# Routing between attention and the experts: how the gate products are laid out, and in what order the top-two search, the one-hot pieces and the second token tile's turn come

**Profiler page.** One profiled execution on the slowest core, in us unless ns is written; L12 is line 12 of the kernel. 1 busy time (PEld: TensorE's weight loads), 2 busy tenths in 40 slices (PEclk: granted clock), 3 DMA queues, 4 the chain that ended last, 5 costly groups with the idle time before them and its releaser, 6 DMA issues.

```text
span 1150.0 us, 19490 instructions
## 1 busy us (share of the span) xinstructions
PE 1122.5 (98%) x6422; PEld 977.7 (85%) x6423; DVE 406.4 (35%) x706; ACT 289.4 (25%) x659; POOL 477.7 (42%) x331
## 2 busy tenths in 40 slices
PE   7999799999999999999999989999999999999998
PEld 6899677888888888888888879999999999999997
DVE  5888632222222222222222233432332323323322
ACT  5888111111111111211211222221121211211212
POOL 5875023588939394856958238320010200200000
PEclk9999899999999999999999999999999999999999
DMA  8988149777424343332434314020020200200000
GB/s 271 297 296 269 47 135 297 251 248 245 149 86 130 99 134 94 119 119 91 147 108 137 101 46 129 18 83 1 1 82 0 65 17 0 82 0 0 28 1 28
DMA packets 62881, 127.96 MB, mean 111 GB/s; under 512 B 11104, under 2 KB 22880, under 8 KB 62848
## 3 DMA queue, kind: packets, MB, share of 16 engines
q0 software_dynamic: 18128, 64.42, 18.9%
q1 hardware_dynamic: 32768, 41.34, 10.7%
q10 hardware_dynamic: 11952, 21.76, 5.5%
HBM read 94.16 MB, written 33.33 MB: 111 GB/s over the span
## 4 chain that ended last, share of the span: by engine, by line
PE 93%; DVE 3%; DMA 1%; ACT 1%; SPq 1%; issue 1%; ACTq 0%; DVEq 0%
PE bank L565 14%; PE bank L567 14%; PE bank L566 14%; PE bank L688 4%; PE bank L689 4%; PE bank L690 4%; PE wide L690 4%; PE wide L689 4%; PE wide L688 4%; PE wide L706 3%; PE wide L510 3%; PE wide L708 3%; PE wide L707 3%; PE wide L633 2%; PE bank L473 2%; PE wide L485 1%
## 5 line engine op out<-in xcount | busy, mean ns | idle before, releaser
L1141 POOL TENSOR_TENSOR wts<-stage,cfs 128x1024 fp32r<-128x1024 f32 x82 | 156.1, 1903 | 116.2 <-PE bank L567 106.5
L1143 POOL TENSOR_TENSOR wts<-stage,wts 128x1024 fp32r<-128x1024 f32 x82 | 197.2, 2405 | 6.4
L896 DVE TENSOR_TENSOR hid<-wide,hid 128x512 fp32r<-128x512 f32 x86 | 59.5, 692 | 260.1 <-ACT hid L1044 260.1
L565 PE MATMUL bank<-wts,hid 128*128 x344 | 139.3, 405 | 0.5 <-issue 0.5
L565 PE MATMUL bank<-wts,xin 128*128 x336 | 136.9, 407 | 2.0 <-DVE xin L890 1.5
L1222 POOL DMA_INDIRECT rest<-ysort,posi x36 | 35.0, 971 | 247.4 <-PE bank L671 237.7
L567 PE MATMUL bank<-wts,hid 128*128 x344 | 136.2, 396 | 0.0
L1044 ACT CAST hid<-wide 128x512 fp32r<-128x512 f32 x86 | 50.5, 588 | 337.6 <-PE wide L633 313.9
L566 PE MATMUL bank<-wts,hid 128*128 x344 | 135.2, 393 | 0.0
L567 PE MATMUL bank<-wts,xin 128*128 x336 | 132.4, 394 | 0.0
L566 PE MATMUL bank<-wts,xin 128*128 x336 | 131.7, 392 | 0.0
(11 more groups left out here) (144 smaller groups left out, 1880.3 us busy)
## 6 DMA issues: line engine op xcount, KB each, us to landing
stage<-wexp POOLq DMA_DIRECT2D x64, 512.0 KB, 4.1
ysort<-rest ACTq DMA_DIRECT2D x43, 256.0 KB, 2.0
xsort<-rest SPq DMA_DIRECT2D x40, 256.0 KB, 2.8
rest<-xsort ACTq DMA_DIRECT2D x40, 256.0 KB
stage<-wffn POOLq DMA_DIRECT2D x18, 512.0 KB, 4.1
arena<-vt SPq DMA_DIRECT2D x24, 260.0 KB, 4.7
arena<-kt SPq DMA_DIRECT2D x24, 256.0 KB, 3.7
arena<-qt SPq DMA_DIRECT2D x24, 192.0 KB, 4.7
```

What stands on the lines that cost most here:

```text
L565: pe.matmul(dst, lhs[:, 0, c, :], w_hi_at, start=first, stop=False)
L896: nc.vector.tensor_tensor(hT[:, 1, cs, :], wide[0][:, half, :].rearrange("p (c i) -> p c i", c=4), hT[:, 0, cs, :].bitcast(F32), ALU.subtr ...
L1141: nc.gpsimd.tensor_tensor(hi, stage[u][:], cvec(K_ONE, 1).to_broadcast([P, CH]), ALU.mult).then_inc(w_hi, 1)
L1143: nc.gpsimd.tensor_tensor(lo, stage[u][:], hi.bitcast(F32), ALU.subtract).then_inc(w_lo, 1)
```

**Old kernel.**

| | before |
|---|---|
| median of 3 runs (lowest to highest) | 1155.69 us (1155.17 to 1168.97) |
| the profiled execution's own time | 1151.83 us |
| its span | 1150.0 us |
| PE (TensorE) busy | 1122.5 us (98%) |
| DVE (VectorE) busy | 406.4 us (35%) |
| ACT (ScalarE) busy | 289.4 us (25%) |
| POOL (GpSimd) busy | 477.7 us (42%) |
| chain that ended last, by engine | PE 93%, DVE 3%, DMA 1%, ACT 1% |
| granted TensorE clock, 100 to 115 us | 1.00 |
| 115 to 125, 125 to 137, 137 to 147 us | 0.95, 0.90, 0.66 |
| 147 to 157, 157 to 200 us | 1.00, 1.00 |

**Task.**

```python
logits = x @ w_gate
noise_scale = np.log1p(np.exp(x @ w_noise))
noisy_logits = logits + noise_scale * noise
top2 = np.argpartition(-noisy_logits, 2, axis=1)[:, :2]
top2_l = np.take_along_axis(noisy_logits, top2, axis=1)
top2_l = top2_l - top2_l.max(-1, keepdims=True)
top2_w = np.exp(top2_l)
top2_w /= top2_w.sum(-1, keepdims=True) + 1e-09
out = np.zeros((N, D), dtype=np.float32)
for e in range(E):
    for k in range(2):
        mask = top2[:, k] == e
        if not mask.any():
            continue
        h = np.maximum(x[mask] @ w1[e], 0.0)
        out[mask] += top2_w[mask, k, None] * (h @ w2[e])
```

**Change tried.** There are four parts.

- For the last batch, the gate products of the two halves of the heads go to two column tiles of TensorE (output rows 0 to 15 and 32 to 47 of one bank) and no longer to two column ranges of the same 16 rows. They are copied into rows 0 to 15 and 32 to 47 of `turned`, and `to_rows` sums and turns both with a single product against two stacked 16x16 identities, where it had two products.
- The sums of the first 13 columns' logits (VectorE) and their softplus (ScalarE) move one pipeline step forward, and the whole top-two search is run once over columns 0 to 12 ahead of the wait for the last batch's logits, and once over columns 13 to 17 behind it. It was run once over all 18 columns behind the wait.
- The four pieces in which the one-hot table is made cover 4, 6, 4 and 4 columns, no longer 4, 5, 5 and 4.
- The first token tile's transposed copy stands in other columns of `xin`; the second tile is turned by TensorE between the two halves of the first tile's layer 1 and no longer behind it, and layer 1 of the second tile comes ahead of the turn of the first tile's second hidden half. ScalarE and VectorE follow the same order.

```diff
-        SLOT_PARTS = [(0, 4), (4, 9), (9, 14), (14, 18)]
+        SLOT_PARTS = [(0, 4), (4, 10), (10, 14), (14, 18)]
...
             def to_rows(lo, hi):
                 for k in range(lo, hi):
-                    for kind in range(2):
-                        mm = pe.matmul(bank[0][:, 16 * k:16 * k + 16], turned[:, kind, P * k:P * k + P], ident[0:16, 0:16],
-                                       start=(kind == 0), stop=(kind == 1))
+                    mm = pe.matmul(bank[0][:, 16 * k:16 * k + 16], turned[:, P * k:P * k + P], cfs[0:48, K_TWO:K_TWO + 16],
+                                   start=True, stop=True)
...
-                    for kind in range(2):
-                        for i in range(2):
-                            mm = pe.matmul(ps_l[0:16, kind * QT:(kind + 1) * QT], wgate[:, 2 * kind + i, :],
+                    for i in range(2):
+                        for kind in range(2):
+                            mm = pe.matmul(ps_l[32 * kind:32 * kind + 16, 0:QT], wgate[:, 2 * kind + i, :],
                                            xT_sb[:, 2 * kind + i, :], start=(i == 0), stop=(i == 1))
...
-            pe.wait_ge(r_members, 1)
+            pe.wait_ge(r_members, 2)
...
             def layer1_first():
...
                     mm.then_inc(m_h, 1)
+                    if j == 0:
+                        turn_x(1)
...
             layer1_first()
-            turn_x(1)
             turn_h(0, 0, first=True)
+            layer1(1)
             turn_h(0, 1, first=True)
-            expert_step(1)
+            slot = pe.value_load(tile_slot[0:1, 0:1], min_val=0, max_val=1)
+            layer2(0, 0, slot, first=True)
+            turn_h(1, 0)
+            turn_x(2)
+            layer2(0, 1, slot)
+            turn_h(1, 1)
...
+                if isinstance(t, int) and t == TILES:
+                    dve.wait_ge(l_in, 64)
+                    nc.vector.tensor_tensor(lp[:, 0:EARLY], lp[:, 0:EARLY], ld[:, 0:EARLY], ALU.add).then_inc(l_summed, 1)
+                    half = slice(0, LEAD)
+                    nc.vector.tensor_tensor(lp[half, EARLY], lp[half, EARLY], ld[half, EARLY], ALU.add).then_inc(l_summed, 1)
                 if exists(t - 1):
                     dve.wait_ge(pv, 2 * t)
...
+            def best_two(part):
+                n = part.stop - part.start
+                iota_e = cvec(K_RANK, E).unsqueeze(1).to_broadcast([P, n, E])
+                def wide_of(v):
+                    return v.unsqueeze(2).to_broadcast([P, n, E])
+                def pick(src, top, k):
+                    link(nc.vector.tensor_reduce(top, src, AX.X, ALU.max))
+                    link(nc.vector.tensor_tensor(eq[:, part], src, wide_of(top), ALU.is_equal))
+                    link(nc.vector.tensor_tensor(cand[:, part], eq[:, part], iota_e, ALU.mult))
+                    link(nc.vector.tensor_reduce(small[:, k, part], cand[:, part], AX.X, ALU.max))
+                link(nc.vector.tensor_tensor(nl[:, part], soft[:, part], noise_sb[:, part], ALU.mult))
+                link(nc.vector.tensor_tensor(nl[:, part], nl[:, part], lp[:, part, 0:E], ALU.add))
+                pick(nl[:, part], small[:, 0, part], 1)
+                link(nc.vector.tensor_tensor(oh1[:, part], cand[:, part], wide_of(small[:, 1, part]), ALU.is_equal))
+                link(nc.vector.scalar_tensor_tensor(out=nl2[:, part], in0=oh1[:, part], scalar=-3.0e38, in1=nl[:, part],
+                                                    op0=ALU.mult, op1=ALU.add))
+                pick(nl2[:, part], small[:, 2, part], 3)
+                nc.vector.tensor_tensor(oh2[:, part], cand[:, part], wide_of(small[:, 3, part]),
+                                        ALU.is_equal).then_inc(r_members, 1)
             dve.wait_ge(r_soft, 2)
-            link(nc.vector.tensor_tensor(nl[:, 0:EARLY], soft[:, 0:EARLY], noise_sb[:, 0:EARLY], ALU.mult))
-            link(nc.vector.tensor_tensor(nl[:, 0:EARLY], nl[:, 0:EARLY], lp[:, 0:EARLY, 0:E], ALU.add))
+            best_two(slice(0, EARLY))
             late = slice(EARLY, TT)
...
+            best_two(late)
...
                     nc.vector.tensor_scalar(h_sb[:, 512 * j:512 * (j + 1)], bank[j][:], 0.0, None,
                                             ALU.max).then_inc(m_relu, 1)
+                    if first and j == 0:
+                        rest_x(1)
                 rest_h(t, 0)
-                if not last:
+                if not last and not first:
                     rest_x(t + 1)
                 rest_h(t, 1)
...
-                if isinstance(t, int) and t == TILES + 1:
+                if isinstance(t, int) and t == TILES:
                     act.wait_ge(l_summed, 1)
                     softplus(slice(0, EARLY))
```

More of the change, by code:

```diff
@@ L73 @@
 K_ONE = K_RANK + E
-KF = K_ONE + E
+K_TWO = K_ONE + E
+KF = K_TWO + 16
 LAST = (BATCH - 1) * SEQ
@@ L126, in build @@
         rinv = sb("rinv", [QT, 2, PAIRS])
-        ARENA = 10500 + TPB * PAIRS * P // 2
+        ARENA = 9860 + TPB * PAIRS * P // 2
         early = ExitStack()
@@ L142, in build @@
         xT = xin[:, :, :, 0:P]
+        xT_first = xin[:, :, :, P:2 * P]
         hT = hid[:, :].rearrange("p (s c i) -> p s c i", s=2, c=HC)
@@ L174, in build @@
         ld = part(TT * 16).rearrange("p (i e) -> p i e", i=TT)
-        turned = part(2 * NAT * P, 16).rearrange("p (k n) -> p k n", k=2)
+        turned = part(NAT * P, 48)
         x_logits = [arena[0:QT, x_at + c * ROW:x_at + c * ROW + 2 * (ROW - 16)]
@@ L189, in build @@
         cand_room = part(MT * (E - 1))
-        assert at[0] <= ARENA - 2 * NAT * P - KR - HF // 2 - TT * (E + 32) - TPB * PAIRS * P // 2, at[0]
+        assert at[0] <= ARENA - NAT * P - KR - HF // 2 - TT * (E + 32) - TPB * PAIRS * P // 2, at[0]
         at[0] = 0
@@ L595, in layer1_first @@
                     for c in range(DC):
-                        pe.matmul(ps_h[j][:], xT[:, 0, c, :], wslice(a[c]), start=(c == 0), stop=False)
-                        pe.matmul(ps_h[j][:], xT[:, 0, c, :], wslice(a[c] + EW), start=False, stop=False)
+                        pe.matmul(ps_h[j][:], xT_first[:, 0, c, :], wslice(a[c]), start=(c == 0), stop=False)
+                        pe.matmul(ps_h[j][:], xT_first[:, 0, c, :], wslice(a[c] + EW), start=False, stop=False)
                     pe.wait_ge(m_xlo, 1)
                     for c in range(DC):
-                        mm = pe.matmul(ps_h[j][:], xT[:, 1, c, :], wslice(a[c]), start=False, stop=(c == DC - 1))
+                        mm = pe.matmul(ps_h[j][:], xT_first[:, 1, c, :], wslice(a[c]), start=False, stop=(c == DC - 1))
                     mm.then_inc(m_h, 1)
+                    if j == 0:
+                        turn_x(1)
             def layer1(t):
@@ L639, in expert_step @@
                 slot = pe.value_load(tile_slot[0:1, bass.ds(t - 1, 1)], min_val=0, max_val=1)
-                layer2(t - 1, 0, slot, first=isinstance(t, int) and t == 1)
+                layer2(t - 1, 0, slot)
                 turn_h(t, 0)
@@ L769, in _ @@
             nc.vector.memset(lp[:, EARLY + 1:TT], 0.0)
-            nc.vector.memset(turned[:, :, 0:LEAD], 0.0).then_inc(t_cleared, 1)
+            nc.vector.memset(turned, 0.0).then_inc(t_cleared, 1)
             dve.wait_ge(mask_in, 16)
@@ L781, in link @@
                 dve.wait_ge(rchain, done[0])
-            S3 = [P, TT, E]
             rows_at, nl2, cand, eq, reach = work
             oh1, oh2 = ohs[:, 0], ohs[:, 1]
-            iota_e = cvec(K_RANK, E).unsqueeze(1).to_broadcast(S3)
-            def wide_of(v):
-                return v.unsqueeze(2).to_broadcast(S3)
             dve.wait_ge(const_in, 32)
@@ L885, in _, with rest_x @@
             link(nc.vector.tensor_tensor(gate_w[:, 1, :], small[:, 5, :], gate_w[:, 0, :], ALU.mult))
-            def rest_x(t):
+            def rest_x(t, dst=xT):
                 dve.wait_ge(m_xhi, t + 1)
-                nc.vector.tensor_tensor(xT[:, 1, :, :], bank[3][:, 0:512].rearrange("p (c i) -> p c i", c=DC),
-                                        xT[:, 0, :, :].bitcast(F32), ALU.subtract).then_inc(m_xlo, 1)
+                nc.vector.tensor_tensor(dst[:, 1, :, :], bank[3][:, 0:512].rearrange("p (c i) -> p c i", c=DC),
+                                        dst[:, 0, :, :].bitcast(F32), ALU.subtract).then_inc(m_xlo, 1)
             def rest_h(t, half):
@@ L905, in expert_step @@
                                             ALU.max).then_inc(m_relu, 1)
+                    if first and j == 0:
+                        rest_x(1)
                 rest_h(t, 0)
-                if not last:
+                if not last and not first:
                     rest_x(t + 1)
                 rest_h(t, 1)
-            rest_x(0)
+            rest_x(0, xT_first)
             expert_step(0, first=True)
@@ L1011, in step @@
                 if last_batch(t - 2):
+                    act.wait_ge(t_cleared, 1)
                     act.wait_ge(logits, t - 1)
                     at_col = LEAD + QT * ((t - 2) % TPB)
```

(15 more changed lines are left out.)

**Predicted.** Behind attention TensorE is busy almost without a break, so routing's gains before its first expert product pass to the end. 2.3 + 1.0 + 1.5 + 0.3 = 5.1 us gave 1150.6 us, 0.4% faster, range 1148.5 to 1153.5 us.

**Outcome.** The kernel now needs 0.6% less time.

The kernel after took 1145.74 us in the median of 9 runs (1144.37 to 1148.42). The kernel before took 1155.17 us in the median of 9 runs beside it (1151.1 to 1168.97). The ratio is 0.994 with a 95% interval of 0.9925 to 0.9955. On the 1153 to 1154 us that the kernel before takes on average in its later sets of 31 and 22 runs that is 6.9 us faster, between 5.2 and 8.6 us. The 1168.97 us run fell in a slower state and is left out of the ratio. The two medians above lie 9.4 us apart, more than the ratio says; this text goes by the ratio and its interval.

What follows compares the result with a forecast made beforehand.

Steps and rivals of the forecast that it cites:

- The search: Top-two search behind attention: late addition 1.1 us earlier, eleven late operations 1.2 us shorter in all; 2.3 us counted.
- The step that the early search, and not TensorE, would set the addition: Routing: early search ends about 123.85 us, late logits stand about 123.6, so the addition starts about 123.85, not 124.98.
- The one-hot pieces: Routing's one-hot table: 6-column piece about 1.0 us, VectorE done 1.1 us earlier, TensorE's 36 products end 1.0 us earlier.
- The wait ahead of the second tile's layer 1: First expert work on TensorE: the 1.49 us wait goes, its turn hidden behind half a layer; 1.5 us counted.
- The column tiles: Gate products in attention could overlap, up to 0.3 us in each of some five steps; 0.3 us counted in all.
- The starting time: Time of the kernel before, 1155.69 us from three runs, from which the 5.1 us sum was taken to give 1150.6.
- The rival that would have made it slower: Expert work's first 7 us at half clock after a late clock return: costs about 7 us, some 1158 us; no separate chance.

Runs made afterwards that it cites:

- the kernel with the gap filled: Kernel before plus 16 products on constants in TensorE's 2.0 us gap ahead of the second token tile's layer 1; 1152.63 us median, ratio 1.0006.

**Why the prediction was wrong, and what in it was right.**

The direction and the path were right, and so was the kind of gain named for each part behind attention. The time was not: 1150.6 us with a range of 1148.5 to 1153.5 us was forecast, and 1145.74 us was measured. Two steps failed. The term for the wait ahead of the second token tile's layer 1 was mis-sized (1.5 us, measured 2.0), and the sum was taken from a starting time, 1155.69 us, that was 2 to 4 us too high. One part of the difference is left open.

The main cause of the measured gain is that the routing's path between attention and the second expert layer became shorter. Behind that path the kernel before takes 988.0 us and the kernel after 987.5 us, so whatever the path loses passes to the end. Compared with traces in which the granted clock did not disturb the stretch, 2.0 us come from the earlier turn of the second token tile, 1.2 us from the shorter late search, 1.2 us from the even one-hot pieces, and 1.0 us from the late logits being ready sooner, together 5.5 us before rounding, where 4.8 us were forecast for these. With the second token tile's earlier turn alone, the stretch from TensorE's turn (transposition) of the first token tile to the first layer 2 product fell from 15.64 to 13.61 us. With the three other parts and without that turn the token list came 19.40 us behind the start of attention's last normalisation, and 22.88 us with the routing as before: 3.5 us sooner.

- **The search (forecast 2.3 us).** Two halves: the addition of the late logits 1.1 us earlier, the operations behind it 1.2 us shorter. The second measured 1.2 us. The first measured 1.0 us: from attention's last normalisation to that addition the kernel after takes 4.51 us, and four of the five kernels without the column tiles 5.52 or 5.55 us. (The trace of before has 5.88 us there, since the granted clock was 0.76 between 123 and 125 us and the last turning products took 1.83 us for 1.51.) The step that the early search, and not TensorE, would set the addition was right: with the tiles and the search together the addition waits for nothing.
- **The one-hot pieces (forecast 1.0 us).** Measured 1.2 us. Reading two rates out of one line (1024 elements in 730 ns, 1280 in 1661 ns) was right: the piece of 1536 elements took 977 ns, where about 1.0 us was forecast.
- **The wait ahead of the second tile's layer 1 (forecast 1.5 us).** This term was mis-sized: 2.03 us with this part alone. The forecast took the 1.49 us that the profile's idle column shows in the kernel before:

```profile
153.33 0.46 PE L583 MATMUL bank<-ident_r,rest_r 128*128 128x128 f32 x4
153.63 1.18 PE L633 MATMUL wide<-ident_r,rest_r 128*128 128x128 f32 x8
...
156.31 0.49 PE L565 MATMUL bank<-wts,xin 128*128 x1 [1.49 <-DVE xin L890]
```

  From start to start there is more. Four turns take 0.30 us (153.33 to 153.63), so eight would have taken 0.6 us, but layer 1 starts 2.68 us after the first of the eight: 2.1 us are waiting. About 0.35 us of it is a second wait inside the merged line of eight: its last four turns wait for VectorE's relu of the second hidden half (in the kernel with the gap filled, where the line is split, they start 0.65 us after the first four). The other 1.7 us lie ahead of layer 1: sixteen extra products, put in there, started 1.69 us ahead of layer 1 and made the whole stretch only 0.04 us longer. The idle column shows 1.49 us of that, as it counts from a modelled end. With layer 1 of the second tile between the two halves, both waits are hidden.
- **The column tiles (forecast 0.3 us in attention).** The products did overlap, 0.51 us busy for 0.83 us, but attention did not reliably give time back: over four steps the three kernels with the tiles took 17.27, 17.01 and 17.62 us for 17.52 us. What holds them up is not shown. No run supports the 0.3 us as a fixed term; that it is near the mean of the three is chance. What the tiles are worth lies behind attention, where the turning products are half as many: alone they brought the addition of the late logits 1.2 us nearer.
- **The starting time.** The forecast took its 5.1 us from 1155.69 us, the median of three runs. The kernel before has medians of 1153.51 and 1152.7 us in the later sets of 31 and 22 runs, though again 1155.17 us in the 9 beside the kernel after. Its time goes with the granted clock: in the 25 of these 53 executions with a mean clock of 0.994 or more the median is 1151.6 us, in the other 28 it is 1154.3 us. The profiled execution took 1151.83 us at a mean clock of 0.994. The gains were read from its trace; the 5.1 us taken from its time would have given 1146.7 us, 1 us above what was measured. A range of 5 us around a median of three was too narrow for that.
- **The rival that would have made it slower** (the granted clock, low during the routing, returns late and the first 7 us of expert work run at half clock, 1158 us) did not come about in the kernel after: the clock was 1.00 between 142 and 157 us. In no trace did the expert products start at half clock. What two traces (the split search alone, and all parts but the turn) show is another thing: the clock had returned, fell again behind the wait, and cost 1.6 us.

What stays open: the measured 6.9 us (5.2 to 8.6) is more than the 5.5 us of the path, though the interval holds it. Much of the rest goes with the clock. The kernel after had a mean clock of 0.994 or more in 7 of its 9 executions, and their median is 1145.7 us, 5.9 us less than the 1151.6 us of the kernel before at such clocks. So at like clocks the difference is close to the path, and what goes beyond it stands in the executions with a lower clock, 28 of the 53 of the kernel before and 2 of the 9 after. This grouping was made behind the runs and over different sets, and why the kernel before has more such executions is not shown. The wait ahead of layer 1 is hardly the reason: the four experiments that keep it open had low clocks in 10 of 41 executions, and filling it with products changed nothing that time can show (ratio 1.0006, 0.9984 to 1.0028).

That the one pair of traces differs by 7.0 us holds chance too: the kernel after was already 0.8 us ahead at attention's sixth last normalisation (96.43 for 97.22 us), ahead of the first changed gate product (the tiles alone, which clear the same larger part of `turned` at the start, show 97.28 us). TensorE had one stop of 0.5 us fewer between 170 and 200 us, and the kernel before lost 0.3 us to a lower clock.

**What to carry to other kernels.**

Size a TensorE wait by the distance from start to start of the products around it, less their usual step: the idle column begins at modelled ends, and a merged line can hide a second wait (here 1.49 us shown, 2.0 us won). Look for one line whose instructions have very different rates for nearly the same number of elements: here the one-hot pieces with 5 columns took nearly twice as long for an element as those with 4 or 6, and shifting one column between two pieces won 1.2 us of path. When an effect is a few tenths of a per cent, take the starting time from many runs, or from the profiled execution if the gains are read from its trace, and compare stretches of the trace and not only medians, since the sets of runs spread by more than the effect.

**What the runs showed of the hardware.**

- Comparisons (`is_equal`) of two 16-bit operands on VectorE took 0.62 to 0.67 us from start to start for 1024 elements in rows of 4 and 0.90 us for 1536 in rows of 6, but 1.35 and 1.47 us for 1280 in rows of 5. The two pieces of 5 started at an even and at an odd column; other lengths and starts were not tried.
- Eight TensorE products, each with 16 output rows of 96 float32 elements, took 0.51 us of busy time spread over two column tiles and issued in turn, and 0.83 us in one.
- The granted clock fell to half behind a wait of about 2 us of TensorE in two of the five traces that have this wait open, and that cost 1.6 us each time; in one of them (the split search alone) it had been 1.00 between 146 and 153 us, with TensorE busy for 6.65 of these 7 us. It did not fall there in the three traces without the wait. On so few traces that is a hint and no rule, and filling the wait did not change the average time.
